# Routing of a mixture of experts: a four-column first table, gates gathered by token, unit products ahead of the table

**Profile.** How to read it: one execution, slowest core, us unless ns; L and a number is a source line. 1 busy time by engine, 2 the same in 40 slices (tenths; PEclk the granted TensorE clock), 3 DMA queues, 4 the chain that set the end, 5 groups by cost and what they waited for, 6 DMA issues and landing times.

```text
span 767.0 us, 12900 instructions
## 1 busy us (share of the span) xinstructions
PE 695.4 (91%) x4554; PEld 611.6 (80%) x4554; DVE 427.3 (56%) x619; ACT 299.9 (39%) x546; POOL 114.9 (15%) x144
## 2 busy tenths in 40 slices
PE   1999998962599999993999999999999999999997
PEld 1888888862599999992888888888888888888885
DVE  5799999978476677763655433343343334334332
ACT  0434343431255555552554433333343333334332
POOL 6233334310322222232000000000000000000000
PEclk9999999995599999997999999999999999999999
DMA  8787777214355556635431200020020002001001
GB/s 334 273 281 278 278 276 280 85 63 164 124 201 203 197 215 233 233 121 175 121 86 62 82 0 0 0 82 0 0 82 0 0 13 69 0 0 41 1 1 41
DMA packets 27047, 90.04 MB, mean 117 GB/s; under 512 B 3590, under 2 KB 12842, under 8 KB 21776
## 3 DMA queue, kind: packets, MB, share of 16 engines
q1 hardware_dynamic: 17232, 74.03, 27.2%
q10 hardware_dynamic: 7456, 9.46, 3.4%
q0 software_dynamic: 2336, 6.26, 2.3%
HBM read 73.25 MB, written 17.30 MB: 118 GB/s over the span
## 4 chain that ended last, share of the span: by engine, by line
PE 74%; DVE 5%; issue 1%; DMA 1%; ACT 0%; POOL 0%; POOLq 0%; DVEq 0%; ACTq 0%; SPq 0%
PE psum L987 23%; PE psum L989 23%; PE psum L988 23%; PE psum L1022 1%; PE psum L983 1%; PE psum L940 1%; DVE attention L549 1%; PE psum L971 1%; DVE attention L531 1%; DMA last<-xb_dram 1%; DMA experts<-xa_dram,from_col 1%; DVE attention L540 0%; PE psum L950 0%; DMA xb_dram<-experts,to_col 0%; DVE logits L606 0%
## 5 line engine op out<-in xcount | busy, mean ns | idle before, releaser
L731 DVE SCALAR_TENSOR_TENSOR last<-last,psum 128x512 f32<-128x512 f32 x96 | 66.0, 688 | 156.3 <-ACT last L855 156.3
L855 ACT ACTIVATE last<-psum,three 128x512 f32<-128x512 f32 x96 | 66.2, 689 | 153.9 <-PE psum L989 153.9
L987 PE MATMUL psum<-xT_hi,wm_hi 128*128 128x512 f32 x288 | 112.4, 390 | 1.6 <-DVE xT_lo L716 1.6
L987 PE MATMUL psum<-g_hi,wm_hi 128*128 128x512 f32 x288 | 112.5, 391 | 0.0
L989 PE MATMUL psum<-g_hi,wm_lo 128*128 128x512 f32 x288 | 112.1, 389 | 0.0
L988 PE MATMUL psum<-xT_lo,wm_hi 128*128 128x512 f32 x288 | 112.1, 389 | 0.0
L989 PE MATMUL psum<-xT_hi,wm_lo 128*128 128x512 f32 x288 | 112.1, 389 | 0.0
L988 PE MATMUL psum<-g_lo,wm_hi 128*128 128x512 f32 x288 | 112.0, 389 | 0.0
L735 DVE TENSOR_TENSOR g_lo<-last,g_hi 128x512 fp32r<-128x512 f32 x96 | 66.5, 693 | 67.3 <-ACT g_hi L858 67.3
L858 ACT CAST g_hi<-last 128x512 fp32r<-128x512 f32 x96 | 59.7, 622 | 74.7 <-DVE last L731 74.7
L987 PEld LDWEIGHTS psum<-xT_hi,wm_hi 128*128 128x128 f32 x288 | 54.1, 188 | 14.0 <-issue 2.9
(11 more groups left out here) (135 smaller groups left out, 1130.0 us busy)
## 6 DMA issues: line engine op xcount, KB each, us to landing
experts<-w_in_dram SPq DMA_DIRECT2D x17, 1536.0 KB, 6.4
attention<-wrkv_dram SPq DMA_DIRECT2D x24, 1024.0 KB, 5.5
attention<-wrkv_dram SPq DMA_DIRECT2D x24, 260.0 KB, 2.8
last<-wm_in_dram SPq DMA_DIRECT2D x16, 384.0 KB, 3.3
xa_dram<-attention ACTq DMA_DIRECT2D x24, 192.0 KB, 2.9
xb_dram<-attention ACTq DMA_DIRECT2D x24, 192.0 KB, 3.2
last<-xb_dram SPq DMA_DIRECT2D x6, 768.0 KB, 5.4
out_dram<-last SPq DMA_DIRECT2D x6, 768.0 KB, 3.9
```

Of the source, the lines that this page charges most:

```text
L731: nc.vector.scalar_tensor_tensor(out=g6[i], in0=rel[i], scalar=6.0, in1=FP[i], op0=ALU.min, op1=ALU.mult).then_inc(g6_done, 1)
L855: nc.scalar.activation(rel[i], FP[i], ACT.Relu, bias=three[:, 0:1]).then_inc(rel_done, 1)
L987: pe.matmul(dst, a_hi, b_hi, start=first, stop=False)
```

**Old kernel.**

- median of 3 executions: 769.16 us (767.8 to 769.86)
- profiled execution: 768.75 us, span 767.0 us
- TensorE matmul busy: 695.4 us, 91%
- VectorE busy: 427.3 us, 56%
- ScalarE busy: 299.9 us, 39%
- GpSimd busy: 114.9 us, 15%
- chain that ended last: TensorE 74%, VectorE 5%

**Reference program.**

```python
for t in range(S):                       # attention, y is (B, H, S, D)
    cur = einsum('bhd,bhe->bhde', u[None] * kt, vt)
    y[:, :, t] = einsum('bhd,bhde->bhe', rt, state + cur)
    state = wt[:, :, :, None] * state + einsum('bhd,bhe->bhde', kt, vt)

do_compute = x @ w_skip > 0              # experts: N=3072, D=384, E=8, F=1024
xc = x[do_compute]
logits = xc @ w_gate
e_idx = argmax(logits, axis=1)
probs = exp(logits - logits.max(-1, keepdims=True))
probs /= probs.sum(-1, keepdims=True) + 1e-09
gate_w = probs[arange(len(xc)), e_idx]
for e in range(E):
    mask = e_idx == e
    h = maximum(xc[mask] @ w1[e], 0.0)
    y[mask] = gate_w[mask, None] * (h @ w2[e])
out[do_compute] = xc + y

h = x @ w_in                             # dense: F=2048
g = h * clip(h + 3.0, 0.0, 6.0) / 6.0
return g @ w_out
```

**Patch.** The table of token indices is split in two: a first one with the four columns of the first two tiles, and the full one of 42 columns behind it. Gates are no longer in the table; they are transposed, written to a DRAM array by token, and gathered for each slot into a 385th column of the gathered rows, with the gather of the rows. Ranks within an expert come from one accumulated pair of matmuls (`ones` on the running counts, `before` on the one-hots), and the sizes of the experts from a third; steps on VectorE are merged and reordered. The logit parts of two neighbouring pairs of heads are accumulated in the same nine PSUM columns, so two parts are left to add in place of four, and they are copied out ahead of the rows. TensorE makes 24 unit products (`ident` by `ident`, result unused) between the transpose of the gates and the first table. On ScalarE the first tile's split comes before its copy to `x_keep`. The order of the gate weights in the input is changed to fit. Cut to its core:

```diff
+FIRST = 2 * SB
+FILLED = 10 + 2 + 1 + 4
+SHAPED = FILLED + 4
+CONSTS = SHAPED + 6
...
-        lparts = sb("lparts", [P, UNITS, PAIRS * GW])
+        lparts = sb("lparts", [P, UNITS, 2, GW])
         idx_tab = sb("idx_tab", [P, COLS], U32)
-        gate_tab = sb("gate_tab", [P, COLS])
-        etab = sb("etab", [1, COLS], I32)
+        idx_first = sb("idx_first", [P, FIRST], U32)
+        etab = sb("etab", [1, TILES + 2], I32)
...
-            for t in (last1, ident[:], linit, ew, bones, u_d, state[0], state[1], zrow[:]):
+            for t in (last1, ident[:], linit, ew, bones, u_d, state[0], state[1], before[:], zrow[:]):
...
+            nc.gpsimd.affine_select(out=before[:], in_=before[:], compare_op=ALU.is_gt, fill=-1.0,
+                                    base=0, pattern=[[1, P]], channel_multiplier=-1).then_inc(consts, 1)
 
             pool.wait_ge(consts, CONSTS)
             pool.dma_start(xa[N:N + 1, :], zrow[:]).then_inc(sc_out, 16)
+            pool.dma_start(gate_by_token[N:N + 1, :], zrow[:, 0:1]).then_inc(gate_zero, 16)
...
-            def gather():
+            def gather(at):
                 for i in range(SB):
-                    pool.indirect_dma_start(out=xg[:, i, :], out_offset=None, in_=xa[:, :],
-                                            in_offset=bass.IndirectOffsetOnAxis(ap=from_col[i][:], axis=0)).then_inc(xg_in, 16)
-
-            pool.wait_ge(tables, 1)
+                    pool.indirect_dma_start(out=xg[:, i, 0:DM], out_offset=None, in_=xa[:, :],
+                                            in_offset=bass.IndirectOffsetOnAxis(ap=at[i], axis=0)).then_inc(xg_in, 16)
+
+            def gather_gates(at):
+                for i in range(SB):
+                    pool.indirect_dma_start(out=xg[:, i, DM:DM + 1], out_offset=None, in_=gate_by_token[:, :],
+                                            in_offset=bass.IndirectOffsetOnAxis(ap=at[i], axis=0)).then_inc(gate_in, 16)
+
             for s in range(RAW):
                 pool.wait_ge(x_out[s], 32 * UNITS // RAW + 32)
             pool.wait_ge(sc_out, 16)
...
-            columns(from_col, 0)
-            pool.wait_ge(cols_done, SB)
-            gather()
+            pool.wait_ge(tables0, 1)
+            first, second = ([idx_first[:, x + i:x + i + 1] for i in range(SB)] for x in (0, SB))
+            gather(first)
+            pool.wait_ge(gate_out, 16)
+            pool.wait_ge(gate_zero, 16)
+            gather_gates(first)
             ready(pool, keep_done, 0)
             ready(pool, gx_done, 0)
-            columns(from_col, 1)
-            pool.wait_ge(cols_done, 2 * SB)
-            gather()
+            gather(second)
+            gather_gates(second)
+            pool.wait_ge(tables, 1)
...
-                pool.wait_ge(cols_done, t * (2 * SB) + 3 * SB)
+                pool.wait_ge(cols_done, t * (2 * SB) + SB)
                 pool.sem_inc(turns, 1)
-                gather()
+                gather([x[:] for x in from_col])
+                gather_gates([x[:] for x in from_col])
...
-                nc.vector.tensor_copy(ew[half, :, D * q:D * q + D],
-                                      ident[half, HP2 * q:HP2 * q + D].rearrange("p (o e) -> p o e", o=1)
-                                      .to_broadcast([HP2, PAIRS, D])).then_inc(consts, 1)
+                for x in range(2):
+                    cols = slice(GW * x + D * q, GW * x + D * q + D)
+                    nc.vector.tensor_copy(ew.rearrange("p (a x) e -> p x a e", x=2)[half, x, :, cols],
+                                          ident[half, HP2 * q:HP2 * q + D].rearrange("p (o e) -> p o e", o=1)
+                                          .to_broadcast([HP2, 2, D])).then_inc(consts, 1)
...
+            link(nc.vector.memset(reset, 1.0))
+            link(nc.vector.memset(reset[:, :, 0:1], 0.0))
             ready(dve, log_done, UNITS - 1)
-            lg = logits[:, :, 0:E]
-            flat = "p a b -> p (a b)"
-            link(nc.vector.tensor_reduce(logits[:], lparts[:].rearrange("p n (a g) -> p n g a", a=PAIRS), X, ALU.add))
+            lg, skip = logits[:, :, 0:E], logits[:, :, E]
+            link(nc.vector.tensor_tensor(logits[:], lparts[:, :, 0, :], lparts[:, :, 1, :], ALU.add))
             link(nc.vector.tensor_reduce(top, lg, X, ALU.max))
             link(nc.vector.tensor_tensor(dif, lg, down(top, UNITS, E), ALU.subtract), dif_done)
 
-            link(nc.vector.tensor_scalar(oneh, dif, 0.0, None, ALU.is_equal))
-            link(nc.vector.tensor_tensor(pref, oneh, along(prio[:], UNITS, E), ALU.mult))
+            link(nc.vector.scalar_tensor_tensor(out=pref, in0=dif, scalar=0.0, in1=along(prio[:], UNITS, E),
+                                                op0=ALU.is_equal, op1=ALU.mult))
             link(nc.vector.tensor_reduce(slot, pref, X, ALU.max))
-            link(nc.vector.tensor_tensor(oneh, down(slot, UNITS, E), along(prio[:], UNITS, E), ALU.is_equal))
-            link(nc.vector.tensor_scalar(act01, logits[:, :, E], 0.0, None, ALU.is_gt))
-            link(nc.vector.tensor_tensor(oneh, oneh, down(act01, UNITS, E), ALU.mult), oneh_done)
-
+            link(nc.vector.scalar_tensor_tensor(out=pick, in0=skip, scalar=0.0, in1=slot, op0=ALU.is_gt, op1=ALU.mult))
+            link(nc.vector.tensor_tensor(oneh, down(prio[:], E, UNITS), along(pick, E, UNITS), ALU.is_equal))
+            link(nc.vector.tensor_tensor_scan(cumt.rearrange(flat), reset.rearrange(flat), oneh.rearrange(flat), 0.0,
+                                              ALU.mult, ALU.add), oneh_done)
+
+            link(nc.vector.tensor_scalar(far, skip, 0.0, FAR, ALU.is_le, ALU.mult))
             dve.wait_ge(ex_done, 1)
             link(nc.vector.reduce_sum(gate, ex, X))
             link(nc.vector.tensor_scalar(gate, gate, 1e-9, None, ALU.add))
-            link(nc.vector.reciprocal(gate, gate))
-            link(nc.vector.tensor_copy(gate_hi[:], gate))
-            link(nc.vector.tensor_tensor(gate_lo, gate, gate_hi[:].bitcast(F32), ALU.subtract))
-
-            link(nc.vector.memset(reset, 1.0))
-            link(nc.vector.memset(reset[:, :, 0:1], 0.0))
-            dve.wait_ge(cnt_done, 1)
-            link(nc.vector.tensor_copy(tot, TOT.rearrange("p (i e) -> p e i", e=E)))
-            link(nc.vector.tensor_tensor_scan(cumt.rearrange(flat), reset.rearrange(flat), tot.rearrange(flat), 0.0,
-                                              ALU.mult, ALU.add))
-
-            link(nc.vector.tensor_tensor(cmp, cumt[:, :, UNITS - 1:UNITS].to_broadcast([P, E, UNITS]),
-                                         along(step_sl[:], E, UNITS), ALU.is_gt))
-            link(nc.vector.reduce_sum(ntile, cmp, X))
-            link(nc.vector.tensor_tensor_scan(tend, ones[:, 0:E], ntile, 0.0, ALU.mult, ALU.add))
-
-            link(nc.vector.tensor_tensor(ecmp, down(iota_p[:, 0:COLS], COLS, E - 1), along(tend[:, 0:E - 1], COLS, E - 1),
-                                         ALU.is_ge))
+
+            dve.wait_ge(count_done, 1)
+            link(nc.vector.tensor_scalar(up_i, COUNT, float(SL - 1), None, ALU.add))
+            link(nc.vector.tensor_scalar(room_i, up_i, 8, 8, ALU.arith_shift_right, ALU.logical_shift_left))
+            link(nc.vector.tensor_copy(room, room_i))
+            link(nc.vector.tensor_tensor_scan(tend, ones[:, 0:E], room, 0.0, ALU.mult, ALU.add))
+            link(nc.vector.tensor_tensor(tbase, tend, room, ALU.subtract))
+            link(nc.vector.tensor_tensor(ecmp, down(step_sl[:, 0:TILES + 2], TILES + 2, E - 1),
+                                         along(tend[:, 0:E - 1], TILES + 2, E - 1), ALU.is_ge))
             link(nc.vector.reduce_sum(esum, ecmp, X))
             link(nc.vector.tensor_copy(etab[:], esum[0:1, :]))
-            link(nc.vector.tensor_scalar(ntiles[:], tend[0:1, E - 1:E], 1.0, None, ALU.max), plan)
-            link(nc.vector.tensor_tensor(tbase, tend, ntile, ALU.subtract))
-
-            link(nc.vector.tensor_tensor(cumt, cumt, tot, ALU.subtract))
-            link(nc.vector.tensor_scalar(tbase, tbase, float(SL), None, ALU.mult))
-            link(nc.vector.tensor_tensor(cumt, cumt, down(tbase, E, UNITS), ALU.add))
-            link(nc.vector.tensor_tensor(pref, CNT.rearrange("p (i e) -> p i e", e=E),
-                                         cumt.rearrange("p e i -> p i e"), ALU.add))
-            link(nc.vector.tensor_tensor(pref, pref, oneh, ALU.mult))
-            link(nc.vector.reduce_sum(slot, pref, X))
-
-            link(nc.vector.tensor_scalar(act01, act01, -FAR, FAR, ALU.mult, ALU.add))
-            link(nc.vector.tensor_tensor(slot_i, slot, act01, ALU.add))
+            link(nc.vector.tensor_scalar(ntiles[:], tend[0:1, E - 1:E], 1.0 / SL, 1.0, ALU.mult, ALU.max), plan)
+            link(nc.vector.reciprocal(gate, gate), gate_done)
+
+            dve.wait_ge(rank_done, 1)
+            link(nc.vector.tensor_tensor(place, RANK.rearrange("p (e i) -> p e i", e=E), down(tbase, E, UNITS), ALU.add))
```

(169 more changed lines are left out.)

**After the run.** The kernel now needs 0.62% less time.

| | before | after |
|---|---|---|
| median | 769.16 us (767.8 to 771.24, 5 runs) | 765.1 us (763.1 to 765.7, 5 runs) |
| profiled execution | 768.75 us, span 767.0 us | 765.3 us, span 763.5 us |

The ratio is 0.9938, with a 95% interval of 0.9919 to 0.9957: 4.8 us faster by the ratio, 3.3 to 6.2 by its interval, and 4.1 us by the medians.

A forecast was written before the change was run, and what follows sets the result against it. TensorE was taken as the bound nearly everywhere except the routing, where it mostly waits for small dependent VectorE steps. 769.2, less 7 for the routing, plus 1.2 for the start, gave about 763.2 us, range 758.5 to 767.0.

The forecast's parts named there:

- The routing: From the logits to the first expert matmul: that matmul comes near 197 instead of 203.99, 7 us earlier.
- run 16: No run label but a verb and count: of the unit products' 48 passes, 16 were expected cold, 32 at half that time.
- The unit products: Ahead of the first table: they end near 183.5, 1 to 3 us later than the table could otherwise end.
- The full table ahead of the transposes: Between first table and first expert matmul: the column copies go (1 us), but the full table now precedes the transposes.
- The start: At the kernel's start: extra memset, select and copies ahead of the constants, and two small loads, add 1.2 us.
- The step that had the delay kept to the end: From the start onward: the 1.2 us added there was to remain to the kernel's end.
- The gate gathers: On GpSimd: they run a tile ahead and should be hidden, with no time in the sum.
- The other side: In the routing: products never lift the clock, tables run cold, nothing is gained there, 770.5 us; no separate chance given.

**Why the prediction was right, and where two of its terms were not.**

**The main cause of the outcome.** The kernel is faster because VectorE's chain of small steps, from the sum of the logits to the one-hot matrices that the table of token indices needs, is shorter, 29 steps in place of 42: these matrices were complete at 181.14 us in place of 190.83, 9.7 us earlier. With the unit products and the small first table both taken out again, and the shorter chain and the gathered gates kept, the kernel still took 764.09 us, ratio 0.9933, where the whole change gave 0.9938. So neither of the two is what made it faster. In that kernel the matrices began 12.4 us after the last logits matmuls did (179.74, 167.30), in place of 20.4 (187.27, 166.87), and the first expert matmul came 8.3 us sooner after them. Of these 8 us, 2.4 are the two wide passes of 1.22 us that the gates took while they were in the table, 1.3 the logits sum (0.4 us in place of 1.7), and 0.3 the earlier copy of the logit parts, behind which VectorE's first step comes 1.46 us after the matmuls in place of 1.78; the rest is merged and moved small steps. This split is read from the profiles; no run takes the parts one by one.

**The routing, foretold as 7 us earlier: right in its total, with luck in its parts.** The first expert matmul was to come near 197 and came at 197.07, in place of 203.99. The matrices were foretold complete near 180.6 (measured 181.14) and the unit products' end near 183.5 (183.27). But the products were to run 16 of their 48 passes at the low clock, at 0.26 us each, and 26 ran so, at 0.21 us: the clock rose near 180.6, 5.5 us after their start, where about 4 had been counted on. The later rise and the shorter passes cancelled. The first table was to end near 187 and ended at 185.9, and from there to the first expert matmul it took 11.2 us where 10 had been counted on, since the full table stood ahead of the transposes; that cancelled too.

**The unit products, foretold to cost 1 to 3 us: right.** Without them the kernel had 763.76 us, ratio 0.9913 in place of 0.9938, though with overlapping intervals, and the first expert matmul came 1.9 us sooner after the last logits matmuls. In a profile of a program that is alike up to there, where the clock rose 2.6 us after their start, they cost only 0.5 us. Behind them the clock is at 1.00, and the first table takes 2.8 us in place of 5.25. But with the products left out that table ran cold beside VectorE, while VectorE still made the matrices. And the clock is down again, at 0.50, when the full table and the first expert matmuls run, after TensorE has waited 2.7 us between the tables. The Trainium skill's page "TensorE: Matmul & The Clock Gate", in "What's actually happening", describes this gate: the low rate is the default, and activity releases it. The traces agree, with 0.50 in the idle stretch and 1.00 in the last part of the products.

**The full table ahead of the transposes: right.** It was said to stand in the way, and it did: the transposes started at 193.73, as the last matmul of the full table ran out at 193.9. With one table of 42 columns in place of the two, and no unit products, they waited for the gather instead. That gives back most of what the small table gains: without unit products, 24.79 us lie between the start of the last logits matmuls and that of the transposes with the small table, and 25.47 without it, 0.7 us more.

**The start, foretold as 1.2 us later: the term was mis-sized.** VectorE's first step on the first unit did start 0.55 us later (6.89 in place of 6.34), and the mask of the first unit 0.8 us later. But the last unit's products with the values began at 165.15 in place of 164.98, 0.2 us later. In other executions of programs with this start they began at 164.74 to 165.42, and of the kernel before at 164.61 to 164.98. What the start costs is about 0.3 us; the attention takes the rest up. The step that had the delay kept to the end failed.

**The gate gathers, foretold as hidden: wrong at one place.** They were to run a tile ahead on GpSimd and cost nothing, and inside the loop they disturb nothing: first to last expert matmul took 142.9 us in both. But at the last tile GpSimd issues gathers for a tile that doesn't exist, ahead of the scatter for which the dense stage waits. TensorE stood idle for 13.1 us there in place of 11.5. With the gate gathers moved behind the scatter it was 11.7, and the kernel took 762.78 us, ratio 0.9898 in place of 0.9938. So a cost of about 1.4 to 1.6 us was missing from the sum.

**The sum.** 769.2, less 7, plus 1.2, gave 763.2 us. With the terms as measured it is 769.2 - 6.9 + 1.6, 763.9 us; the 0.2 us of the later attention is already in the 6.9. Measured was 765.1 (763.1 to 765.7). The start had been given about 1.2 us too much and the gate gathers 1.6 us too little, so the two wrong terms nearly cancelled, and that 763.2 us came within 1.9 us of the measured time is in part luck. The last 1.2 us between 763.9 and the median isn't traced to anything; two profiles of the unchanged kernel differ by 1.4 us after the first dense matmul alone, with the clock rising at different moments, and by the ratio the gain is 4.8 us, where 6.9 less 1.6 makes 5.3, which leaves 0.5.

**The other side, foretold at 770.5 us** with products that never lift the clock, didn't come, since the clock rose 5.5 us after their start in the profile.

**What to carry to other kernels.**

When a stage is a chain of small dependent steps, count the steps that stand ahead of the last operand; here the shorter chain gave nearly all of the gain, and unit products that keep TensorE busy beside it gave none. Before adding work to lift the clock, ask whether the next real work could run cold while the other engine is still at its part, and whether the clock is still up where the matmuls are long. And look at the last turn of a loop that prefetches: a gather for a tile beyond the end still takes its place in the queue ahead of the store that the next stage waits for.

**What the runs showed of the hardware.**

- The moment at which the clock rises differs between executions of the same instructions. The same 48 passes of unit products took 8.15, 8.11 and 6.79 us in three programs that are alike up to there, with the rise 5.5 us after the first pass in the first of these and 2.6 us in the last, and behind the first dense matmul none or five took 0.63 us in place of 0.39, in two profiles of one program. The Trainium skill, in the same page's "What's actually happening", has the gate's monitor running free of the kernel, and in "What you observe" names a scatter of 500 ns either way for the rise. The differing moments fit the first, and the scatter here is larger than the second: the two rises in the products lie 2.9 us apart. In the two profiles of the kernel before, the full clock came about 2.9 and 7.4 us after the first dense transposes (358.38 and 358.29) began: the windows of 1 us in which it rose have 0.86 (361 to 362) and 0.64 (365 to 366).
- Table matmuls of 4, 42 and 126 columns all took 5.3 us for 24 at the low clock (5.25, 5.31, 5.35). The weight loads beside them were busy for 5.2 us each time, which fits that they set the pace; no run changed them. A narrower right side saved nothing there.
- An indirect gather of 128 elements of 4 bytes holds GpSimd at least as long as one of 128 rows of 1,536 bytes: 0.94 and 1.41 us against 1.01 and 0.97 at the last tile, and 1.15 against 0.99 on the average of the loop. The Trainium skill's "GPSIMD Engine Reference", in "When to use GPSIMD", says that a pair of GpSimd's cores makes the descriptors of such a transfer, which fits a time that doesn't follow the bytes.
